# Attention kernel: a new beginning, the denominators' floor on GpSimd, four split key tiles instead of an alternation, and other orders at the end of the attention

**Profile.** One profiled execution on the slowest core, in us unless ns is written; L12 is line 12 of the kernel. 1 busy time (PEld: TensorE's weight loads), 2 busy tenths in 40 slices (PEclk: granted clock), 3 DMA queues, 4 the chain that ended last, 5 costly groups with the idle time before them and its releaser, 6 DMA issues.

```text
span 685.2 us, 10351 instructions
## 1 busy us (share of the span) xinstructions
PE 643.5 (94%) x3684; PEld 589.7 (86%) x3684; DVE 392.9 (57%) x642; ACT 308.4 (45%) x611; POOL 225.4 (33%) x238
## 2 busy tenths in 40 slices
PE   3599999999999998989999789999999999999998
PEld 2499988989989988978988779998999999999996
DVE  3378899999999989259955777522222222221112
ACT  2478777777868787344543444331112011201110
POOL 0615364638374534168714347321000000000000
PEclk9999999999999999989999989999999999999999
DMA  6846455555656421111014223000000000000001
GB/s 174 232 104 167 124 147 123 148 128 142 152 139 158 112 71 32 25 30 47 13 26 159 77 109 122 1 1 15 31 0 1 21 25 0 0 29 18 1 1 46
DMA packets 38729, 50.56 MB, mean 74 GB/s; under 512 B 18528, under 2 KB 22880, under 8 KB 38688
## 3 DMA queue, kind: packets, MB, share of 16 engines
q1 hardware_dynamic: 38688, 50.03, 26.8%
HBM read 25.00 MB, written 3.19 MB: 41 GB/s over the span
## 4 chain that ended last, share of the span: by engine, by line
PE 77%; DVE 16%; issue 3%; ACT 3%; DMA 1%; SPq 0%; POOL 0%; DVEq 0%; POOLq 0%
PE psum L1273 58%; PE psum L1360 7%; PE psum L1335 7%; DVE gate L1024 3%; DVE neg_max L973 3%; PE psum L1353 2%; PE psum L1354 2%; DVE x_lo L1030 1%; DVE sums L994 1%; DVE den_floor L1002 1%; DVE den_e L1004 1%; PE psum L1481 1%; DVE g_lo L1060 1%; DVE hash_bits L962 1%; DMA pencol<-in_pen_in 1%
## 5 line engine op out<-in xcount | busy, mean ns | idle before, releaser
L1242 DVE SCALAR_TENSOR_TENSOR h_lo<-psum,h_hi 128x384 fp32r<-128x384 f32 x64 | 35.7, 558 | 171.1 <-ACT h_hi L915 171.1
L915 ACT ACTIVATE h_hi<-psum 128x384 fp32r<-128x384 f32 x64 | 31.5, 492 | 177.2 <-PE psum L1273 177.2
L718 ACT ACTIVATE probs<-psum,neg_max 128x768 f32<-128x768 f32 x96 | 86.9, 905 | 27.3 <-DVE neg_max L973 26.2
L973 DVE TENSOR_REDUCE neg_max<-psum 128x1 f32<-128x770 f32 x96 | 91.0, 948 | 14.1 <-PE psum L1273 11.9
L1273 PE MATMUL psum<-a1k,a1q 128*128 128x384 f32 x192 | 79.4, 414 | 9.8 <-ACT probs L718 7.7
L1273 PE MATMUL psum<-unt_hi,w_hi 128*128 (+1 forms) x256 | 87.0, 340 | 0.0
L1273 PE MATMUL psum<-unt_lo,w_hi 128*128 (+1 forms) x256 | 86.2, 337 | 0.0
L1273 PE MATMUL psum<-unt_hi,w_lo 128*128 (+1 forms) x256 | 85.9, 336 | 0.0
L1273 PE MATMUL psum<-w_lo,h_hi 128*128 128x512 f32 x192 | 75.9, 395 | 0.0
L1273 PE MATMUL psum<-w_hi,h_lo 128*128 128x512 f32 x192 | 75.8, 395 | 0.0
L1273 PE MATMUL psum<-w_hi,h_hi 128*128 128x512 f32 x192 | 74.6, 389 | 0.0
(11 more groups left out here) (154 smaller groups left out, 1411.8 us busy)
## 6 DMA issues: line engine op xcount, KB each, us to landing
w_raw<-in_w SPq DMA_DIRECT2D x8, 1024.0 KB, 7.7
qk_raw<-in_qk SPq DMA_DIRECT2D x16, 384.0 KB, 4.9
a1k<-qk_hi SPq DMA_DIRECT2D x32, 192.0 KB, 3.3
a1q<-qk_hi SPq DMA_DIRECT2D x16, 192.0 KB, 2.8
a2q<-qk_hi SPq DMA_DIRECT2D x16, 192.0 KB, 3.5
a1q<-qk_lo SPq DMA_DIRECT2D x16, 192.0 KB, 3.8
a2k<-qk_lo SPq DMA_DIRECT2D x16, 192.0 KB, 3.8
v<-in_v SPq DMA_DIRECT2D x16, 192.0 KB, 3.1
```

The source lines that it names most:

```text
L718: act.activation(halves(probs[u % PBUF][:, :]), ring("s", u), ACT.Exp, bias=neg_max[:, col:col + 1], accum_out=den[:, col:col + 1]).then_i ...
L915: act.activation(h_hi[:, (j % 2) * HALF:(j % 2 + 1) * HALF], psum[:, j % 2, 0:HALF], ACT.Relu).then_inc(h_hi_ready, 1)
L973: dve.tensor_reduce(neg_max[:, col:col + 1], psum[:, bank:bank + 2, 0:HALF + 1], AX.XY, ALU.max, negate=True).then_inc(max_done, 1)
L1242: dve.scalar_tensor_tensor(h_lo[:, half], psum[:, j % 2, 0:HALF], 0.0, bits(h_hi[:, half]), ALU.max, ALU.subtract).then_inc(h_lo_ready, 1)
```

**Starting point.**

| what | value |
|---|---|
| median of 3 runs | 686.54 us (685.88 to 687.7) |
| profiled execution, its own time | 687.0 us |
| its span in the trace | 685.2 us |
| mean granted clock of TensorE | 0.987 |
| TensorE (PE) busy | 643.5 us, 94% |
| VectorE (DVE) busy | 392.9 us, 57% |
| ScalarE (ACT) busy | 308.4 us, 45% |
| GpSimd (POOL) busy | 225.4 us, 33% |

**Reference program.**

```python
# attention: B, H, S, D = 2, 8, 768, 64
scale = 1.0 / np.sqrt(D)
q_bits = (np.einsum('bhsd,dk->bhsk', q, proj) > 0)      # 6 bits a row: a hash bucket
k_bits = (np.einsum('bhsd,dk->bhsk', k, proj) > 0)
mask = q_bucket[:, :, :, None] == k_bucket[:, :, None, :]
scores = np.where(mask, scale * np.matmul(q, k.transpose(0, 1, 3, 2)), -1000000000.0)
scores = scores - np.max(scores, axis=-1, keepdims=True)
attn = np.exp(scores)
attn = attn / (np.sum(attn, axis=-1, keepdims=True) + 1e-09)
x = np.matmul(attn, v)                                  # heads side by side: (B, S, 512)

# gate: a causal convolution of 5 taps per channel, times a projection
gate = 1.0 / (1.0 + np.exp(-gate_pre))                  # gate_pre[s] = sum_k conv_w[k] * x[s - 4 + k]
x = (gate * (x @ w_val)) @ w_out

# mixing by Fourier transforms, then a feed-forward layer of 2048
u = x + np.real(np.fft.fft(np.fft.fft(x, axis=1), axis=2))
un = (u - mean(u)) / np.sqrt(var(u) + 1e-06)
out = u + np.maximum(un @ w_ch1, 0.0) @ w_ch2
```

**Modification.** The parts that act are below; plain changes of indices in the other engines' loops follow them. At the start the table of scale columns is loaded first, the first two heads are scaled in ScalarE's split, hashed one by one, and their bits written by VectorE straight into the score operands; the loads of heads 2 and 3 are issued at once, and their scaling, splitting and hashing are put after the first exponentials. GpSimd makes the denominators' floor. Evictions add TINY to every weight, so that the extra columns and `even_v` go. Both of the first two banks are split in every pair. At the end, GpSimd makes the four low parts of x, the first tile of values is computed before a product with v, and the convolutions of the last slots run earlier.

```diff
-FIRST = -16
+FIRST = -5
+HASH_1 = 3
-def b_split(g):
-    return g % 2 == 0
 def lows_until(g):
-    return g + (g + 1) // 2
+    return 2 * g
 def hash_at(i):
-    return i // (2 * T) + 1 if i % (2 * T) == 2 and 0 <= i // (2 * T) + 1 < NPAIR else None
+    if i == HASH_1:
+        return 1
+    return i // (2 * T) + 1 if i % (2 * T) == 2 and 2 <= i // (2 * T) + 1 < NPAIR else None
+X_LOWS = (82, 85, 88, 91)
# SyncE (DMA issues)
+            sp.dma_start(pencol[:, :], pen_in).then_inc(pen_loaded, 16)
             load_qk(0)
             sp.dma_start(proj_raw[:, :], proj).then_inc(proj_loaded, 16)
             load_qk(1)
-            sp.dma_start(pencol[:, :], pen_in).then_inc(pen_loaded, 16)
+            stack_hi(0)
+            load_v(0)
             sp.dma_start(ident[:, :], ident_in).then_inc(ident_loaded, 16)
+            load_qk(2)
+            load_qk(3)
+            stack(1)
+            load_v(1)
+            stack_bits(1)
+            for m in range(2):
+                load_wa(m)
+            sp.dma_start(conv_c[:, :], conv_w).then_inc(conv_loaded, 16)
             for i in range(FIRST, UNITS + 4):
-                if i % T == 4 and 0 <= n < NH:
+                if i % T == 5 and 0 <= n < NH:
                     store_rec(n)
-                if i % T == 0 and 1 <= n <= NH:
+                if i % T == 1 and 1 <= n <= NH:
                     spread_rec(n - 1)
...
-                if i == -5:
-                    load_qk(2)
-                    load_qk(3)
# GpSimd
+            def lo_x(c):
+
+                pool.wait_ge(x_hi_ready, c + 1)
+                pool.tensor_tensor(x_lo[:, c * S:(c + 1) * S], xT[:, c * S:(c + 1) * S], bits(x_hi[:, c * S:(c + 1) * S]),
+                                   ALU.subtract).then_inc(x_lo_ready, 1)
+            def add_floors(n):
+
+                cols = slice(n % 2 * T, (n % 2 + 1) * T)
+                pool.wait_ge(probs_ready, T * (n + 1))
+                if n >= 1:
+                    pool.wait_ge(rec_ready, n)
+                pool.tensor_scalar(den_floor[:, :], den[:, cols], 1e-9, S * TINY, ALU.min, ALU.max).then_inc(den_step, 1)
+                pool.wait_ge(den_step, 2 * n + 1)
+                pool.tensor_tensor(den_e[:, :], den_floor[:, :], den[:, cols], ALU.add).then_inc(den_step, 1)
+                if i % T == 4 and 0 <= n < NH:
+                    add_floors(n)
+                if i == FIRST:
+                    scale_qk(2)
+                    scale_qk(3)
+                if i in X_LOWS:
+                    lo_x(X_LOWS.index(i))
# ScalarE
             def hi_qk(n):
                 if n < 2:
-                    act.wait_ge(first_scaled, n + 1)
+                    act.wait_ge(qk_loaded[n], 16)
+                    act.wait_ge(pen_loaded, 16)
+                    act.activation(qk_hi[n][:, :], qk_raw[n][:, :], ACT.Copy, scale=pencol[:, 1:2]).then_inc(qk_hi_ready, 1)
+                    return
+            def stack_first_lo():
+
+                lo = bits(qk_lo[0][:, :])
+                act.wait_ge(first_lo, 1)
+                act.dma_start(bits(a1q[0][D:P, :]), lo[0:D, :]).then_inc(set_loaded[0], 16)
+                act.dma_start(bits(a2k[0][0:D, :]), lo[D:P, :]).then_inc(set_loaded[0], 16)
+
+            def first_scale_kbits():
+
+                act.wait_ge(first_ksign, 1)
+                act.activation(a2k[0][PEN:MX, :], bits(a2k[0][PEN:MX, :]), ACT.Copy, scale=BIG).then_inc(first_kbits, 1)
             def turned_hi(g, b):
-                dst = (pa_hi[g % 2], pb_hi if b_split(g) else pb, pc[g % 2])[b]
-                act.copy(kt_pairs(dst[:, :])[:, :, 0:QW], kt_pairs(psum[:, T_BANK + b, :])).then_inc(pt_ready, 1)
+                dst = (pa_hi[g % 2], pb_hi[g % 2], pc[g % 2])[b]
+                act.activation(dst[:, :], psum[:, T_BANK + b, :], ACT.Copy, bias=TINY).then_inc(pt_ready, 1)
+            hi_qk(0)
+            hi_qk(1)
+            stack_first_lo()
+            first_scale_kbits()
+            scale_kbits(0)
             for i in range(FIRST, UNITS + 4):
+                if i == UNITS + 2:
+                    sigmoids(0)
-                if i % (2 * T) == 8 and 0 <= pair + 2 < NPAIR:
-                    hi_qk(2 * (pair + 2))
-                if i % (2 * T) == 10 and 0 <= pair + 2 < NPAIR:
-                    hi_qk(2 * (pair + 2) + 1)
+                if i % (2 * T) == 8 and 1 < pair + 2 < NPAIR or i == -1:
+                    hi_qk(2 if i == -1 else 2 * (pair + 2))
+                if i % (2 * T) == 10 and 1 < pair + 2 < NPAIR or i == 0:
+                    hi_qk(3 if i == 0 else 2 * (pair + 2) + 1)
# VectorE
-            dve.wait_ge(pen_loaded, 16)
-            scale_qk(0)
...
-            scale_qk(1)
             def lo_qk(n):
 
+                dve.wait_ge(pen_loaded, 16)
                 dve.wait_ge(qk_hi_ready, n + 1)
-                dve.tensor_tensor(qk_lo[n][:, :], qk_raw[n][:, :], bits(qk_hi[n][:, :]), ALU.subtract).then_inc(first_lo, 1)
+                dve.scalar_tensor_tensor(qk_lo[n][:, :], qk_raw[n][:, :], pencol[:, 1:2], bits(qk_hi[n][:, :]),
+                                         ALU.mult, ALU.subtract).then_inc(first_lo, 1)
+            def first_bits():
+
+                q_rows, k_rows = slice(0, 32), slice(D, D + 32)
+                product = ring("first", 0)
+                dve.wait_ge(first_hashed, 1)
+                dve.tensor_scalar(halves(a2k[0][PEN:MX, :]), product[k_rows, :, :], 0.0, pencol[k_rows, 0:1],
+                                  ALU.is_gt, ALU.subtract).then_inc(first_ksign, 1)
+                dve.tensor_scalar(halves(a2q[0][PEN:MX, :]), product[q_rows, :, :], 0.0, pencol[q_rows, 0:1],
+                                  ALU.is_gt, ALU.subtract).then_inc(first_qbits, 1)
             def turned_lo(g, b):
-                hi, lo = ((pa_hi[g % 2], pa_lo[g % 2]), (pb_hi, pb_lo))[b]
+                hi, lo = ((pa_hi[g % 2], pa_lo[g % 2]), (pb_hi[g % 2], pb_lo[g % 2]))[b]
                 dve.wait_ge(pt_ready, 3 * g + b + 1)
-                dve.tensor_tensor(kt_pairs(lo[:, :])[:, :, 0:QW], kt_pairs(psum[:, T_BANK + b, :]), bits(kt_pairs(hi[:, :])[:, :, 0:QW]),
-                                  ALU.subtract).then_inc(pt_lo_ready, 1)
+                dve.scalar_tensor_tensor(lo[:, :], psum[:, T_BANK + b, :], TINY, bits(hi[:, :]),
+                                         ALU.add, ALU.subtract).then_inc(pt_lo_ready, 1)
             def take_sums(p):
-                    dve.tensor_tensor(even_v[rows, :], half_x[p % 2][rows, QW:QW + 1], psum[rows, PV_BANK, QW:QW + 1], ALU.add).then_inc(even_ready, 1)
-                    dve.wait_ge(even_ready, n + 1)
...
-                dve.scalar_tensor_tensor(dst, pair_of(psum[rows, PV_BANK, 0:QW]), even_v[rows, :],
-                                         pair_of(half_x[p % 2][rows, 0:QW]), ALU.add, ALU.add).then_inc(sums_ready, 1)
+                dve.tensor_tensor(dst, pair_of(psum[rows, PV_BANK, 0:QW]), pair_of(half_x[p % 2][rows, :]), ALU.add).then_inc(sums_ready, 1)
             def reciprocals(n):
-                dve.wait_ge(probs_ready, T * (n + 1))
-                dve.tensor_scalar(den_floor[:, :], neg_max[:, cols], BIG / 8, S * TINY, ALU.is_lt, ALU.max).then_inc(den_step, 1)
-                dve.wait_ge(den_step, 2 * n + 1)
-                dve.scalar_tensor_tensor(den_e[:, :], den_floor[:, :], 1e-9, den[:, cols], ALU.min, ALU.add).then_inc(den_step, 1)
                 dve.wait_ge(den_step, 2 * n + 2)
+            lo_qk(0)
+            lo_qk(1)
+            first_bits()
+            sign_bits(0)
             for i in range(FIRST, UNITS + 4):
-                if i in (-15, -13):
-                    lo_qk((i + 15) // 2)
+                if i == UNITS + 2:
+                    for tap in range(KCONV):
+                        convolve(NPAIR - 2, tap)
-                if i % 2 == 1 and 0 <= i < UNITS and b_split(i // 2):
+                if i % 2 == 1 and 0 <= i < UNITS:
                     turned_lo(i // 2, 1)
-                if i % T == 3 and 0 <= n < NH:
+                if i % T == 5 and 0 <= n < NH:
                     reciprocals(n)
-                if i - 1 in X_SLOTS:
-                    lo_x(0, X_SLOTS.index(i - 1))
             for i in range(2 * CT):
                 gate_value(0, i)
             lo_gv(2 * CT - 1)
+            for tap in range(KCONV):
+                convolve(NPAIR - 1, tap)
             for c in range(CT):
                 lo_x(1, c)
-            for tap in range(KCONV):
-                convolve(NPAIR - 2, tap)
-            for tap in range(KCONV):
-                convolve(NPAIR - 1, tap)
# TensorE
+            def hash_first(m):
+
+                out_ps, w = ring("first", m), slice(m * P, (m + 1) * P)
+                pe.wait_ge(qk_hi_ready, m + 1)
+                pe.wait_ge(first_lo, m + 1)
+                for half in range(2):
+                    cols = slice(half * HALF, (half + 1) * HALF)
+                    hi, lo = qk_hi[m][:, cols], qk_lo[m][:, cols]
```

(146 more changed lines are left out.)

31 lines of the change are left out of this document (6 added, 25 removed).

**Estimate beforehand.** It took the attention to load TensorE and VectorE together, its chain of waits on TensorE. 686.5 - 9.6 - 3 - 8 - 3 = 662.9 us, called 664 for VectorE's limit; range 655 to 673 us.

**Outcome.** The edit saved 2.3% of the run time.

The kernel after took 670.62 us (median of 4 runs, 669.42 to 671.68), beside 687.12 us for the kernel before in the same comparison: a ratio of 0.9767, 95% interval 0.9746 to 0.9788, faster by 2.3%, or 16.5 us. The forecast was 664 us with 655 to 673 around it.

A forecast was written before the change was run, and what follows sets the result against it.

The forecast's parts named there:

- The attention: Stretches of twelve units, 32.08 us each, loading TensorE and VectorE together: 9.6 us from odd pairs plus 3 us from floor waits.
- splitting the second bank of odd pairs: Attention's odd pairs: two halves instead of whole float32 take 0.48 us, not 0.88, on TensorE; 0.40 us in 24 pairs, 9.6 us.
- the floor: Two denominator steps leave VectorE in the attention; waits behind them, about 1 us per stretch, shrink in part: 3 us in all.
- VectorE's limit: VectorE busy for about 29 us in a stretch of 30.4; some saving lost there, so 664 us instead of 662.9.
- The beginning: Before the third unit's scores: earlier loads and scaling inside the split bring them from 25.21 to near 17 us, 8 us less.
- The end: Splits of x leave VectorE and a convolution runs while TensorE computes values; TensorE busy 47.60 of 49.00 us, about 3 us back.

**Why the forecast held in the total and failed in its largest term.**

**The kernel got faster by 16.5 us, against 22.5 forecast, because of three gains: 5.9 us at the beginning, 5.9 us in the attention behind it and 5.0 us after its last transposes.** These are spans of the two profiles (685.2 and 668.4 us), cut at the transposes of the third pair (41.41 and 35.55 us) and of the last pair (278.69 and 266.89 us). The attention had been forecast at 12.6 us, and that is the step that failed.

**The attention: 9.6 us for splitting the second bank of odd pairs, 3 us for the floor.** The mechanism of the first was right and shows in every undisturbed odd pair: its transposes come 4.57 us behind those of the pair before instead of 4.95. The forecast multiplied 0.40 us by 24 pairs as if TensorE alone set the pace. Over the four times twelve units in the middle the kernels took 128.04 us before and 128.33 us after, so nothing of it arrived there; the 5.9 us come from the stretches in front (2.8 us) and behind (3.5 us), which were not taken apart. Two things took it back, and both were measured.

The main one is a queue that the change built. It moved the floor of the denominators to GpSimd, where its two steps take 0.2 us each, but put it behind the scaling of x (1.84 us, which starts only when the reciprocals' broadcast has landed) and, in every second head, behind a low part of q and k (1.82 us). VectorE needs the floor for its reciprocal and works in order: it stood 1.13 us. The next tap of the convolution then fell onto GpSimd's second low part, and took 2.46 us. What the forecast said of the floor did happen: behind the 1.39 us floor step of the kernel before the next transposes came after 6.28 us, and in the kernel after they come after 4.57. But two pairs ahead of that place the new wait and the long tap turned 4.95 us into 6.50. With nothing but the floor moved one index earlier in GpSimd's program, the kernel took 663.1 us instead of 670.6, and twelve units took 30.07 us instead of 32.07. With reciprocal, store and broadcast moved earlier as well it took 665.1 us, no less, so the cost of the late broadcast was mainly what was queued behind it. With the floor back on VectorE it took 671.8 us: as placed, the move gained next to nothing; with the floor one index earlier it is worth 8.7 us, where the forecast had 3. The forecast had counted the floor's removal from VectorE and never asked what stood in front of it on the engine that received it.

The smaller one is VectorE's extra eviction of 0.68 us in odd pairs. With the second bank of odd pairs whole again the kernel took 672.2 us, hardly more than with the split: the wait for the floor (1.00 us) and the tap of 2.46 us were there as well, they delayed the next transposes by 0.96 us instead of 1.93, and twelve units took 32.04 us beside 32.07. With the floor moved earlier in both forms, the split was worth 4.6 us (ratios to the kernel before of 0.9661 with it and 0.9728 without, whose intervals do not meet). Without the split TensorE was busy for 30.62 of 30.62 us; with it the stretch was 30.07 us, and the chain of waits ran for 12 us of it over VectorE, busy for 28.92. So of the 1.1 us that TensorE saves in these twelve units half arrives, and of the forecast 9.6 us 4.6. The forecast had said that some of it would meet VectorE's limit and had priced that at 1 us; it is 5 us, and a shift of the floor was needed to see it.

**The beginning: 8 us.** The exponential of the first unit starts at 14.88 us instead of 24.18, and the transposes of the first pair 9.30 us earlier, more than forecast: the wait of 6.60 us that ScalarE had ahead of it is gone, as the forecast said. 3.44 us of it are gone again two pairs later. The second hash had been moved behind one more set of scores, ahead of the first product with v; ScalarE waited 3.79 us for that product, with an exponential behind it that TensorE needed. With the hash at its former index the wait fell to at most 0.8 us, 1.76 of the 3.44 us came back in the trace, and the kernel took 668.95 us, 1.7 us less by the ratios; the intervals overlap, so the trace carries this reading more than the time does. What cost the other 1.7 us stays open.

**The end: 3 us.** It gave 5.0 us. The forecast had looked at busy time alone, in a window from 296 to 345 us; TensorE's 47.60 busy us of 49.00 left 1.4 us there, not 3, and what came back was a wait in front of that window and a clock inside it. Before, ScalarE made the four sigmoids of the gates only behind the last product with v, and TensorE stood 3.27 us, until 296.16, for the first product of gate and values. Its granted clock fell: in the window from 296 to 300 us it was 0.50, the 1.2 GHz level, and from 304 us on 1.00 again (columns: stretch and length, busy us of PE, PEld, DVE, ACT, POOL; clock, DMA). Kernel before:

```profile
296.00:300.00 4.00, 3.84 (x12) 3.84 (x13) 2.38 (x5) 2.97 (x6) 3.44 (x8) 0.50 0.00 0
300.00:304.00 4.00, 4.00 (x20) 4.00 (x19) 2.97 (x7) 1.22 (x3) 2.77 (x5) 0.77 0.21 54
```

Kernel after, the wait that is left and the window behind it, the same work:

```profile
282.02 0.44 PE L1306 MATMUL psum<-x_hi,wa_hi 128*128 128x384 f32 x1 [1.69 <-DVE gv L1107]
```

```profile
282.00:286.00 4.00, 3.98 (x23) 3.98 (x24) 3.55 (x6) 1.84 (x4) 3.61 (x6) 1.00 0.00 0
```

Twelve matmuls fit into 4 us before, 23 after. With sigmoids and one convolution moved ahead, the wait is 1.69 us and the clock stays at 1.00. The first matmul behind the wait comes 17.47 us behind the last transposes before and 15.13 after, 2.3 us less, and the twenty matmuls from there on take 6.17 us before and 3.58 after: 2.6 of the 5.0 us are the clock, a term that the forecast did not have. The Trainium skill, "TensorE: Matmul & The Clock Gate", section "What's actually happening", says that the array's clock is gated by how busy TensorE has been; this trace agrees, 0.50 behind the wait of 3.27 us and 1.00 behind that of 1.69. The length of one wait does not tell it all: at the beginning of the kernel after, the granted clock was 0.50 from 15 to 25 us, behind waits of only 1.97 and 1.37 us with eight matmuls between them. The end was not undone in a run of its own: that these moves brought the 5.0 us rests on the two traces.

**The total** came out inside the range, and partly by luck, because the terms erred both ways: 8 forecast and 5.9 had, 12.6 and 5.9, 3 and 5.0. With the floor one index earlier the kernel was 23.3 us faster (686.4 to 663.1), close to the 22.5 forecast, and that is luck as well: there the floor is worth 8.7 us instead of 3, and the split 4.6 instead of 9.6.

**What to carry to other kernels.**

When an operation moves to another engine, read what stands in front of it in that engine's program, and what that waits for; a 0.2 us step behind a wait for a DMA can hold the engine that it was meant to relieve. A saving on one of two nearly full engines is worth at most the distance to the other: multiply it by the count only after taking the second engine's busy time from the stretch. And a change that seems to bring nothing should be taken out again both with and without the neighbouring edit, since one wait can hide its worth.

**What the runs showed of the hardware.**

- A tap of the convolution, two tensors of 128x764 to 128x767 read from SBUF and one written, took 0.96 us at best and 2.46 us where GpSimd's 128x768 subtraction (115.98 to 117.81) had begun 0.18 us ahead of it (116.16). The row maximum, which reads PSUM, did not stretch: it took 0.96 us beside GpSimd's other subtraction too (113.37, with GpSimd at work from 113.64). The Trainium skill, "SBUF — State Buffer", section "SBUF: two separate sides", says that the second of the two engines stands for the whole of the other's instruction when both read SBUF that way; the trace agrees in kind, 1.65 us of GpSimd's instruction were left and the tap took 1.5 us more than at best.
- Before the change the two floor steps, on 128x6 elements, took 0.16 and 0.17 us when GpSimd was idle (278.19 and 278.39), and 1.01 and 1.39 us beside GpSimd's 128x768 multiplications (134.57 to 137.47). So a small operation was stretched by 1.2 us where the large tap above was stretched by 1.5.
- The form of the weights' eviction with the constant added costs what the copy cost: 0.59 us for the first bank and 0.60 for the second on ScalarE, against 0.58 and 0.60, and 0.69 and 0.68 us on VectorE as before. (The tiles it writes also lost their two extra columns.)
